# Attention before two expert layers: causal masks moved from TensorE into the key bias, and the first two runs of score products joined

**Profiler page.** How to read it: one execution, slowest core, us unless ns; L and a number is a source line. 1 busy time by engine, 2 the same in 40 slices (tenths; PEclk the granted TensorE clock), 3 DMA queues, 4 the chain that set the end, 5 groups by cost and what they waited for, 6 DMA issues and landing times.

```text
span 1079.3 us, 19253 instructions
## 1 busy us (share of the span) xinstructions
PE 1073.0 (99%) x6750; PEld 968.5 (90%) x6750; DVE 704.4 (65%) x1497; ACT 425.4 (39%) x984; POOL 337.1 (31%) x442
## 2 busy tenths in 40 slices
PE   9999999999999999999999999999999999999999
PEld 7777989899898998989899898989989899898997
DVE  7778966666564665657566564756656697586682
ACT  6888637143251523425142341614234433132230
POOL 1445604122140412314041230404223275144420
PEclk9999999999999999999999999999999999999999
DMA  8752211211211121111111111111111002102002
GB/s 191 194 137 71 59 40 40 60 29 51 59 39 39 39 58 38 40 57 39 39 39 58 39 50 47 39 39 39 59 40 59 21 21 78 40 21 78 21 1 88
DMA packets 91702, 59.27 MB, mean 55 GB/s; under 512 B 32736, under 2 KB 78048, under 8 KB 91648
## 3 DMA queue, kind: packets, MB, share of 16 engines
q1 hardware_dynamic: 90416, 58.23, 19.0%
q10 hardware_dynamic: 1232, 0.33, 0.1%
HBM read 56.15 MB, written 2.40 MB: 54 GB/s over the span
## 4 chain that ended last, share of the span: by engine, by line
PE 97%; DVE 1%; issue 0%; ACT 0%; POOL 0%; DVEq 0%
PE bank L1786 15%; PE bank L1788 15%; PE bank L1787 15%; PE bank L1921 14%; PE bank L1922 14%; PE bank L1923 14%; PE bank L1734 2%; PE bank L1771 2%; PE bank L1665 2%; PE bank L1621 1%; DVE kept_c L1267 1%; PE bank L1705 0%; PE bank L1793 0%; PE bank L1814 0%; PE bank L1951 0%; PE bank L1746 0%
## 5 line engine op out<-in xcount | busy, mean ns | idle before, releaser
L702 POOL TENSOR_TENSOR hl<-kept_c,hh 128x320 fp32r<-128x320 f32 (+1 forms) x128 | 104.9, 820 | 525.1 <-ACT kept_c L901 525.1
L1921 PE MATMUL bank<-w2h,hh 128*128 128x512 f32 x680 | 266.3, 392 | 0.0
L1922 PE MATMUL bank<-w2l,hh 128*128 128x512 f32 x680 | 264.9, 390 | 0.0
L1923 PE MATMUL bank<-w2h,hl 128*128 128x512 f32 x680 | 264.9, 390 | 0.0
L1435 DVE SCALAR_TENSOR_TENSOR acc<-bank,P,acc 128x512 f32<-128x512 f32 x135 | 101.3, 750 | 196.2 <-PE bank L1923 196.2
L1786 PE MATMUL bank<-xh,w1h 128*128 128x320 f32 (+1 forms) x704 | 209.9, 298 | 1.0 <-DVE kept_c L1267 0.9
L1267 DVE TENSOR_TENSOR kept_c<-bank,kept_c 128x256 f32<-128x256 f32 (+1 forms) x440 | 183.6, 452 | 38.8 <-PE bank L1788 35.1
L1788 PE MATMUL bank<-xh,w1l 128*128 128x320 f32 (+1 forms) x704 | 208.4, 296 | 0.0
L1787 PE MATMUL bank<-xl,w1h 128*128 128x320 f32 (+1 forms) x704 | 208.4, 296 | 0.0
L899 ACT ACTIVATE hh<-kept_c 128x256 fp32r<-128x256 f32 (+1 forms) x256 | 113.3, 443 | 155.7 <-DVE kept_c L1267 155.7
L799 ACT ACTIVATE kept_one<-bank 128x256 f32<-128x256 f32 (+1 forms) x88 | 34.8, 395 | 322.7 <-PE bank L1788 322.6
(11 more groups left out here) (156 smaller groups left out, 1419.0 us busy)
## 6 DMA issues: line engine op xcount, KB each, us to landing
raw<-in_moe_w SPq DMA_DIRECT2D x32, 512.0 KB, 3.6
raw<-in_moe_w SPq DMA_DIRECT2D x32, 256.0 KB, 2.8
raw<-in_moe_w SPq DMA_DIRECT2D x64, 128.0 KB, 2.7
bias<-cum_dram SPq DMA_DIRECT2D x14, 256.0 KB, 3.5
raw<-in_moe_w_a SPq DMA_DIRECT2D x12, 256.0 KB, 2.9
raw<-in_moe_w_b SPq DMA_DIRECT2D x24, 128.0 KB, 2.9
raw<-in_moe_w_out SPq DMA_DIRECT2D x6, 512.0 KB, 3.7
bias_tail<-cum_dram SPq DMA_DIRECT2D x16, 144.0 KB, 4.2
```

Of the source, the lines that this page charges most:

```text
L702: pool.tensor_tensor(hl[:, 3 - place, columns(b, s)], src[:, 0:width(s)], hh[:, place, columns(b, s)].bitcast(F32), ALU.subtract).then_inc ...
L1921: pe.matmul(bank, hh[:, place, at], w2h[:, place, :], start=(nth == 0), stop=False)
L1922: pe.matmul(bank, hh[:, place, at], w2l[:, place, :], start=False, stop=False)
L1923: ins = pe.matmul(bank, hl[:, 3 - place, at], w2h[:, place, :], start=False, stop=(nth == 3))
```

**Timings so far.**

| what | value |
|---|---|
| median of 3 runs | 1080.98 us (1080.63 to 1081.32) |
| profiled execution, its time | 1081.06 us |
| profiled execution, its span | 1079.3 us |
| PE (TensorE) busy | 1073.0 us, 99% |
| DVE (VectorE) busy | 704.4 us, 65% |
| ACT (ScalarE) busy | 425.4 us, 39% |
| POOL (GpSimd) busy | 337.1 us, 31% |
| share of TensorE in the chain that ended last | 97% |
| granted TensorE clock | 1.00 |

**Task.**

```python
def _attn_ref(q, k, v, s):
    B, H, S, D = q.shape                      # 2, 8, 576, 64
    scores = (1.0 / np.sqrt(D)) * np.matmul(q, k.transpose(0, 1, 3, 2))
    causal = np.triu(np.ones((S, S), dtype=bool), k=1)
    cum = np.cumsum(np.maximum(s, 0.0), axis=-1)
    bias = -(cum[:, :, :, None] - cum[:, :, None, :])
    scores = np.where(causal, -1000000000.0, scores + np.minimum(bias, 0.0))
    scores = scores - np.max(scores, axis=-1, keepdims=True)
    attn = np.exp(scores)
    attn = attn / (np.sum(attn, axis=-1, keepdims=True) + 1e-09)
    return np.matmul(attn, v)

def reference(q, k, v, s, ...):
    x = tokens_by_features(_attn_ref(q, k, v, s))     # 1152 x 512
    # eight experts of 512 -> 1024 -> 512, weighed by a Sinkhorn gate
    x = _moe_ref(x, w_gate, w1, w2)
    # (x @ w_a) * (x @ w_b) @ w_out, 512 -> 1536 -> 512
    return _moe2_ref(x, w_a, w_b, w_out)
```

**Patch.** From the third pair of heads on (pairs 2 to 7), TensorE adds no mask. The key bias in SBUF is laid out in eight blocks of 128 keys per head: blocks 2 to 5 hold the bias of the keys 0 to 511, block 0 holds that of the first 128 keys again, and GpSimd writes bias plus mask into blocks 1, 7 and 6 (for query tiles 0, 1 and 2) and adds the mask in place in block 5 (tile 3) and in the tail's bias. `biased` reads the blocks that belong to its tile, so that the diagonal block comes with its mask. GpSimd does this in two places of a period, `mask_first` for the next pair at its end and `mask_last` for the present pair near its start. The first two pairs keep their masks on TensorE. For all pairs, TensorE makes the products of tiles 0 and 1 and then those of tile 2 at once, before the first transposes of the exponentials, and the orders of the transposes, of ScalarE's and of VectorE's work are moved with it. The loads of the bias get a second small piece for each head, and the tails get a semaphore of their own. Not shown are the declarations of semaphores, and the new offset in ScalarE's copy of the first pair's bias.

```diff
@@ -141,21 +142,34 @@
-    qk, nat, bias, bd, bias_tail, scores, scores_tail, vt, spread = ([None] * 2 for _ in range(9))
+    qk, nat, bd, bias_tail, scores, scores_tail, vt, spread = ([None] * 2 for _ in range(8))
     qk[0], at = sb("qk_0", [PART, 2, 2, S], F32R, slot_at[1])
     nat[0], at = sb("nat_0", [PART, 2, QT, 2, D], F32, at)
     assert at <= slot_at[1] + 2 * 7 * 2 * PART * 4
     qk[1], at = sb("qk_1", [PART, 2, 2, S], F32R, th_end - 2 * 2 * S * 4)
     assert at <= th_end
     at = tl_end - 2 * 2 * S * 4
-    for z in range(2):
-        bias[z], at = sb(f"bias_{z}", [PART, 2, MAIN], F32, at)
+
+
+    bias_0, at = sb("bias_0", [PART, 2, BIAS_BLOCKS * PART], F32, at)
     bd[0], at = sb("bd_0", [PART, 2, PART], F32R, at)
     assert at <= tl_end
     at = hh_at
     for z in range(2):
         bias_tail[z], at = sb(f"bias_tail_{z}", [PART, S], F32, at)
     assert at <= hh_at + N * 4
+
+    last_features = (B * KC - 2) * S * 4
+    bias_1 = [sb("bias_1_0", [PART, BIAS_BLOCKS * PART], F32, 16512 + last_features)[0],
+              sb("bias_1_1", [PART, BIAS_BLOCKS * PART], F32, 16512 + B * KC * S * 4 + last_features)[0]]
+    assert BIAS_BLOCKS * PART <= 2 * S
+
+    def bias_of(z, r):
+        return bias_0[:, r, :] if z == 0 else bias_1[r][:, :]
+
+    def bias_blocks(z, r):
+        return bias_of(z, r).rearrange("p (n s) -> p n s", s=PART)
+
     pT_at = at
     pT, at = sb("pT", [PART, 2, QT, S], F32, at)
...
@@ -411,6 +428,17 @@
+    FIRST_KEYS = 2 * PART
+    TILE_BLOCKS = [slice(1, 2), slice(2, 8, 5), slice(0, 7, 3), slice(2, 6)]
+
+    MASKED_FROM = 2
+
+    def loads_of_bias(p):
+
+        return 4 * (p // 2) + 2 * (p % 2)
+
+
+
     UNIT_NTH = {5: 1, 2: 2, 7: 3, 1: 4, 4: 5, 3: 6, 6: 7, 0: 8}
     BY_DVE = {5: 1, 4: 2, 3: 3}
     BY_ACT = {2: 1, 7: 2, 1: 3, 6: 4, 0: 5}
@@ -515,16 +543,25 @@
             load_nat(1, kf, p, k_loaded)
         def load_bias(p):
+            sp.wait_ge(sc_done, 10 * (p - 2) + 10)
+            load_rows(p)
+            load_tails(p)
+
+        def load_rows(p):
             z = p % 2
-            if p >= 2:
-                sp.wait_ge(sc_done, 10 * (p - 2) + 10)
-            if p > 0:
+            for r in range(2):
+                sp.dma_start(bias_of(z, r)[:, FIRST_KEYS:FIRST_KEYS + MAIN],
+                             cum_ap[2 * p + r:2 * p + r + 1, 0:MAIN].broadcast_to([PART, MAIN])).then_inc(bias_loaded[z], DMA)
+            if p >= MASKED_FROM:
                 for r in range(2):
-                    sp.dma_start(bias[z][:, r, :],
-                                 cum_ap[2 * p + r:2 * p + r + 1, 0:MAIN].broadcast_to([PART, MAIN])).then_inc(bias_loaded[z], DMA)
+                    sp.dma_start(bias_of(z, r)[:, 0:PART],
+                                 cum_ap[2 * p + r:2 * p + r + 1, 0:PART].broadcast_to([PART, PART])).then_inc(bias_loaded[z], DMA)
+
+        def load_tails(p):
+            z = p % 2
             for r in range(2):
                 sp.dma_start(bias_tail[z][r * TAIL:(r + 1) * TAIL, :],
-                             cum_ap[2 * p + r:2 * p + r + 1, :].broadcast_to([TAIL, S])).then_inc(bias_loaded[z], DMA)
+                             cum_ap[2 * p + r:2 * p + r + 1, :].broadcast_to([TAIL, S])).then_inc(tail_loaded[z], DMA)
         def load_v(p):
             z = p % 2
@@ -571,11 +608,13 @@
         sp.wait_ge(zero_set, 2)
         load_v(0)
         sp.wait_ge(cum_stored, DMA)
-        load_bias(0)
-        load_bias(1)
+        load_rows(1)
+        load_tails(0)
         for p in range(PAIRS):
             if p + 2 < PAIRS:
                 load_qk(p + 2)
+            if p == 0:
+                load_tails(1)
             if p in (1, 3):
                 load_unit(p // 2, p // 2, w1f[0, :, :, 0, p // 2, :], w1f[0, :, :, 1, p // 2, :])
             if p == 2:
@@ -645,6 +684,31 @@
             pool.tensor_scalar(tail_recips[:, :], tail_ident[:, :], recips[:, p % 2, TAIL_COLUMN:TAIL_COLUMN + 1], None,
                                ALU.mult).then_inc(rec_wide, 1)
+        def mask_first(p):
+
+            if not (present(p) and p >= MASKED_FROM):
+                return
+            z = p % 2
+            pool.wait_ge(bias_loaded[z], DMA * loads_of_bias(p))
+            mask = maskb[:, :].rearrange("p (o s) -> p o s", o=1)
+            for r in range(2):
+                blocks = bias_blocks(z, r)
+                pool.tensor_tensor(blocks[:, 1:8:6, :], blocks[:, 2:4, :], mask.broadcast_to([PART, 2, PART]), ALU.add)
+                ins = pool.tensor_tensor(blocks[:, 6, :], blocks[:, 4, :], maskb[:, :], ALU.add)
+            ins.then_inc(first_masked, 1)
+
+        def mask_last(p):
+
+            if not (present(p) and p >= MASKED_FROM):
+                return
+            z = p % 2
+            for r in range(2):
+                block = bias_blocks(z, r)[:, 5, :]
+                pool.tensor_tensor(block, block, maskb[:, :], ALU.add).then_inc(last_masked, 1)
+            pool.wait_ge(tail_loaded[z], DMA * 2 * (p // 2 + 1))
+            pool.tensor_tensor(bias_tail[z][:, MAIN:S], bias_tail[z][:, MAIN:S], maskt[:, :],
+                               ALU.add).then_inc(last_masked, 1)
+
         def low_x(p, g):
             if not 0 <= p < PAIRS - 1:
                 return
@@ -706,9 +770,11 @@
         pool.wait_ge(const_set, 6)
         for k in PERIODS:
             spread_tail_queries(k)
+            mask_last(k)
             wide_reciprocals(k - 1)
             low_x(k - 2, 0)
             low_x(k - 2, 1)
+            mask_first(k + 1)
             if k == 2:
                 mix(0, 0, 1)
             if k == 3:
...
@@ -927,15 +993,15 @@
                 first_bias_rows(1)
             exp_tile(k - 1, 2, 1)
             exp_tail(k - 1)
+            exp_tile(k, 0, 0)
             copy_pT(k - 1, 2)
+            high_qk(k + 1, 0)
             copy_pT(k - 1, 7)
-            exp_tile(k, 0, 0)
-            high_qk(k + 1, 0)
             copy_pT(k - 1, 1)
-            high_x(k - 2, 0)
             high_qk(k + 1, 1)
             if k == -1:
                 first_bias_rows(0)
+            high_x(k - 2, 0)
             exp_tile(k, 1, 0)
             high_x(k - 2, 1)
             copy_pT(k - 1, 6)
@@ -1178,9 +1244,16 @@
                 dve.wait_ge(first_bias, 1 if t < 2 else 2)
             elif (t, r) == (0, 1):
                 at_least(dve, pt_mm, 8 * (p - 1))
-                dve.wait_ge(bias_loaded[z], DMA * (4 * (p // 2 + 1) - (2 if z == 0 else 0)))
-            dve.tensor_tensor_reduce(scores[z][:, r, COL[t]:COL[t + 1]], bank[:, col:col + n], bias[z][:, r, 0:n],
-                                     -1.0 / INV, 3.0e38, ALU.add, ALU.min, neg_max[:, z, c:c + 1]).then_inc(sc_done, 1)
+                if p < MASKED_FROM:
+                    dve.wait_ge(bias_loaded[z], DMA * loads_of_bias(p))
+                else:
+                    dve.wait_ge(first_masked, p - MASKED_FROM + 1)
+            elif (t, r) == (3, 1) and p >= MASKED_FROM:
+                dve.wait_ge(last_masked, 3 * (p - MASKED_FROM + 1))
+            blocks = TILE_BLOCKS[t] if p >= MASKED_FROM else slice(2, 2 + t + 1)
+            dve.tensor_tensor_reduce(scores[z][:, r, COL[t]:COL[t + 1]].rearrange("p (n s) -> p n s", s=PART),
+                                     bank[:, col:col + n].rearrange("p (n s) -> p n s", s=PART),
+                                     bias_blocks(z, r)[:, blocks, :], -1.0 / INV, 3.0e38, ALU.add, ALU.min, neg_max[:, z, c:c + 1]).then_inc(sc_done, 1)
         def biased_tail(p, half):
             if not present(p):
...
@@ -1328,12 +1401,12 @@
             scale_x(k - 2, 0)
             low_qk(k, 2)
             scale_x(k - 2, 1)
-            copy_pT(k - 1, 5)
             biased(k, 0, 1)
             biased(k, 0, 0)
+            biased(k, 1, 1)
+            copy_pT(k - 1, 5)
+            biased(k, 1, 0)
             add_eps(k - 1)
-            biased(k, 1, 1)
-            biased(k, 1, 0)
             biased(k, 2, 0)
             copy_pT(k - 1, 4)
             biased(k, 2, 1)
@@ -1662,11 +1735,14 @@
                 for i, (a, b) in enumerate(TERMS):
                     for r in range(2):
                         rows = slice(r * D, (r + 1) * D)
-                        pe.matmul(S_BANK[first + r][:, col:col + n], qk[z][rows, a, 0, t * PART:(t + 1) * PART],
-                                  qk[z][rows, b, 1, 0:n], start=(nth == 0 and i == 0), stop=False)
+                        ins = pe.matmul(S_BANK[first + r][:, col:col + n], qk[z][rows, a, 0, t * PART:(t + 1) * PART],
+                                        qk[z][rows, b, 1, 0:n], start=(nth == 0 and i == 0),
+                                        stop=(p >= MASKED_FROM and nth == len(tiles) - 1 and i == 2))
+            if p >= MASKED_FROM:
+                ins.then_inc(sc_mm, 1)
         def score_masks(p, g):
-            if not present(p):
+            if not 0 <= p < MASKED_FROM:
                 return
             first, tiles = SCORE_TILES[g]
             for nth, (t, col) in enumerate(tiles):
```

(24 more changed lines are left out.)

**Forecast.** The prediction took TensorE as the limit where the change acts, with no gaps in its chain. Sum: 1080.98 - 2.9 (masks) - 1.0 (joined products) + 1.2 (new waits) = 1078.3 us, range 1076.6 to 1080.8.

**Effect.** New time over old: 0.9977, so close to no change.

| kernel | median | range | runs |
|---|---|---|---|
| before | 1080.70 us | 1080.17 to 1081.35 | 16 |
| changed | 1078.22 us | 1077.87 to 1078.52 | 16 |

The changed kernel takes 0.9977 of the time of before, with a 95% interval of 0.9969 to 0.9985. That is 2.5 us less. The forecast of 1078.3 us took 2.7 us off a start of 1080.98 us, the median of three runs; over 16 runs the kernel before took 1080.70 us.

What follows compares the result with a forecast made beforehand.

Steps and rivals of the forecast that it cites:

- Masks: TensorE's chain of waits: mask matmuls of 0.48 us per period go in six of eight periods, saving 2.9 us.
- Joined products: TensorE, first two product runs joined: one 0.15 us change goes in each of seven periods, about 1 us gained.
- The reason for what was given back: Transposes' banks: VectorE's unit 5 copy just in time, ScalarE's unit 2 copy 0.1 to 0.2 us late; about 1.2 us.
- GpSimd in time, no wait: GpSimd's some 2.4 us of mask additions end at 72.5, before the next period at 73.07; no wait expected.
- The feared case: GpSimd's masks end 1.3 us late, TensorE waits six periods: 7.8 us more, about 1086 us; slower by over 0.2%: 0.10.

**Why the prediction was right, point by point.**

The kernel became 2.5 us faster (1080.70 to 1078.22 us) and the forecast was 1078.3 us. The main cause is the one it named: the mask matmuls stood on a saturated TensorE. With the masks moved and every order of work left as before, the kernel took 1078.43 us, 2.3 us of the 2.5. But that the sum came out so close is in part luck: errors in its terms cancelled, and the forecast saving was 2.7 us from a start that three runs had put 0.28 us too high.

- **Masks, forecast 0.48 us in six periods, 2.9 us.** The price per period was right: a steady period fell from 11.47 to 11.00 us with the masks alone. The count was wrong. Only the five steady periods gained. The last one, that of pair 7, isn't set by TensorE but by VectorE's reciprocal, GpSimd's spreading of it in 0.61 and 1.53 us, and only then TensorE. It took 8.73 us up to the attention product, 8.62 us before, and 8.83 us with the masks alone moved. Five times 0.47 us less the 0.21 us lost there is some 2.15 us, where the medians give 2.3 us. Moving the reciprocal a few instructions ahead on VectorE let the last period fall to 7.73 us and the whole to 1076.94 us, which shows where that share of the gain had gone.
- **Joined products, forecast 1.0 us gained in seven periods and 1.2 us given back.** The first two periods, where the masks still stand between the products, gained nothing (18.55 us before, 18.61 us changed). In a steady period the products took 0.80 + 0.72 us apart and 1.33 us together, and one change from products to transposes (0.15 us) went as well: 0.34 us. Given back were 0.24 us. Net it is 0.10 us per period (11.00 to 10.90 us) in five periods. The medians show 0.2 us of gain (1078.43 to 1078.22 us) where 0.2 us of loss was forecast. That last difference is about as small as these runs can tell, their ranges overlap; the periods of the trace carry it.
- **The reason for what was given back** was wrong. The transposes come in numbered units that use two PSUM banks in turn, in the order 5, 2, 7, 1, so unit 7 needs the bank of unit 5 copied out, and unit 1 that of unit 2. The prediction had ScalarE's copy of unit 2 late and VectorE's copy of unit 5 just in time. ScalarE was idle for 0.17 us before its copy, and putting that copy first made the kernel 0.9 us slower (1079.12 us). It is VectorE's copy that TensorE waits for: the weight load of unit 7 sat 0.26 us for it. VectorE isn't late either. With its copy one place earlier it idled 0.44 us for the transposes and the time stayed at 1078.31 us. The new order leaves 0.77 us of TensorE work between the two users of a bank, and the copy takes 0.69 us of that. That this distance is the cause fits every row, and with the old orders, where 1.05 us lay between, the same transposes took 0.69 us in place of 0.80 us. It isn't shown by itself: a longer distance in the new orders wasn't tried.
- **GpSimd in time, no wait.** Right. With no masks made at all the kernel took 1078.04 us, so 3.4 us of GpSimd work per period cost nothing beyond the spread of the runs. The estimate of 2.4 us fits the part made for the next pair (2.2 us); the 1.15 us near the start of the period for the present pair were left out. GpSimd never waited for the added loads. The feared case was real and not far, but priced too high: the forecast had the masks 1.3 us late in six periods, 7.8 us in all. With the masks of the next pair made twice, 2.2 us more work, they came at most 0.7 us late, in five periods, and the time was 1081.07 us: 2.9 us more, all of the gain lost.
- **The masks had to go for the reordering to pay.** The prediction priced the two apart, as terms of one sum. With the new orders and all masks left on TensorE the kernel took 1082.31 us, 1.6 us slower than before: the masks then come straight behind products (0.33 and 0.22 us for 0.22 and 0.11 us), keep the two runs apart, and the wait at unit 7 comes on top, which costs most in the last period (9.32 us, 8.62 us before). This is no sum of two effects.

**What to carry to other kernels.**

Where an engine is saturated for many periods of a pipeline, work taken off it is paid in full in the steady ones, but look at the first and last period by themselves: one of them can hang on another chain and give its share back. When work moves between the two users of a buffer, add up what lies between them and compare it with the copy that frees the buffer; reordering the copying engine doesn't help if it is already waiting. And read the waits of the weight loads beside those of the matmuls, since a wait of 0.26 us there looked like 0.02 us in TensorE's chain. A gap alone isn't a wait, though: in the kernel with the masks alone moved, the weight loads show 0.25 us before unit 7 too, right behind score products, and the copy named for it had ended some 0.3 us before.

**What the hardware showed that was not expected.**

VectorE and GpSimd hold each other up in SBUF, in both directions and for whole instructions, even several in a row. An addition of 9 columns on VectorE took 1.08 us beside GpSimd's mask additions and 0.17 us in all seven periods of the kernel that made none. GpSimd's operation on 64 columns took 1.53 us beside VectorE's additions of two SBUF tensors, and 0.45 us when they were moved away. The first cost nothing; without the second the time was 0.7 us shorter. The Trainium skill says in "SBUF — State Buffer", section "SBUF: two separate sides", that the port pair that the two share is "an **exclusive lock**". Whichever starts first holds it for its whole instruction: any of GpSimd's, or one of VectorE's that runs in a two-port mode or has two inputs in SBUF (these last only against a GpSimd instruction that reads SBUF). GpSimd's 1.53 us beside VectorE's additions of two tensors agree with that. Whether VectorE's 9 columns ran in a two-port mode no trace here shows. And each waited for more than one instruction: VectorE from 73.58 to 74.66 us, beside three of GpSimd's from 73.54 to 74.63 us, and GpSimd from 87.62 to 89.16 us, beside two of VectorE's from 87.52 to 88.94 us.

TensorE pays for leaving the score products, which use 64 rows for each head, for a matmul of 128 rows: the rows show the price, not whether the number of rows is its cause. Four transposes took 0.59 us behind them and 0.44 us elsewhere, and four mask matmuls took 0.33 us behind them and 0.22 us behind transposes. Two runs of products as one took 1.33 us where they had taken 0.80 and 0.72 us. The trace doesn't tell what the engine does in that time.
